# Second-layer product of the first 512 tokens placed among the last tiles of the first stage

## The diff under test

The last block of the first stage gets its own list, `TAIL`. Besides the steps that it had, it holds all 8 steps of the product for the first half: five `x2` steps stand between `hidden` steps of tiles 22 and 23, three behind the last `hidden`. Their `ln_hi` and `ln_lo` stand further ahead in the same list. The reads of half 0 are queued ahead of `TAIL` and wait for the end of tile 20 (`s_hidden` at 21); those of half 1 are queued behind the fifth store, ahead of the last one, and wait for that store instead of for the end of the stage. Half 0 is read into `ln_even` at 32 KB (where the operands of even blocks lay), half 1 into `ln_odd` at 80 KB (where one buffer of the transposed tiles lay), later odd halves into 62 KB. Two weight buffers of the third stage change places, and some waits follow the new places.

```diff
--- before.py
+++ after.py
@@ -168,6 +168,30 @@
         ("hidden", 2, 3), ("expo", 7), ("rsum", 7),
         ("values", 6), ("load_attn", 10), ("norm", 1), ("neg_max", 2), ("probs", 7), ("place_q", 9),
 )
+TAIL = (
+        ("hidden", 21, 0), ("x_hi", 30), ("x_lo", 30),
+        ("probs_t", 31),
+        ("hidden", 21, 1), ("expo1", 20), ("tr", 19), ("spread", 31),
+        ("hidden", 21, 2), ("solu", 20),
+        ("values", 31), ("square", 20),
+        ("hidden", 22, 0), ("x_hi", 31), ("stats", 20), ("ln_hi", 0, 0), ("x_lo", 31), ("ln_hi", 0, 1), ("ln_lo", 0, 0),
+        ("hidden", 21, 3), ("ln_hi", 0, 2), ("ln_lo", 0, 1), ("ln_hi", 0, 3), ("ln_lo", 0, 2),
+        ("hidden", 22, 1), ("norm", 20), ("neg_max", 21),
+        ("hidden", 22, 2), ("ln_lo", 0, 3), ("expo1", 21), ("tr", 20),
+        ("x2", 0, 0), ("solu", 21), ("square", 21),
+        ("hidden", 22, 3), ("ln_hi", 0, 4), ("stats", 21), ("ln_lo", 0, 4),
+        ("x2", 0, 1), ("neg_max", 22), ("expo1", 22),
+        ("x2", 0, 2), ("norm", 21), ("solu", 22), ("ln_hi", 0, 5), ("tr", 21), ("square", 22),
+        ("hidden", 23, 0), ("ln_lo", 0, 5), ("ln_hi", 0, 6), ("stats", 22),
+        ("x2", 0, 3), ("ln_lo", 0, 6), ("norm", 22),
+        ("hidden", 23, 1), ("ln_hi", 0, 7), ("tr", 22),
+        ("x2", 0, 4), ("ln_lo", 0, 7),
+        ("hidden", 23, 2),
+        ("hidden", 23, 3),
+        ("x2", 0, 5), ("neg_max", 23), ("expo1", 23),
+        ("x2", 0, 6), ("solu", 23), ("square", 23),
+        ("x2", 0, 7), ("stats", 23), ("norm", 23), ("tr", 23),
+)
 OF_UNIT = ("scores", "shift", "expo", "rsum", "probs", "probs_t", "spread", "values", "x_hi", "x_lo", "load_attn", "place_q")
 
 
@@ -185,28 +209,33 @@
     add(*START)
 
 
-    for t in range(1, BLOCKS + 1):
+    def with_stores(step):
+        add(step)
+        if step[0] == "tr" and step[1] % GROUP == GROUP - 1:
+            add(("store_ln", step[1] // GROUP))
+            if step[1] // GROUP == HALVES - 2:
+                for c in range(4):
+                    add(("load_ln", 1, c))
+
+    for t in range(1, BLOCKS - 1):
         for kind, offset, *rest in BLOCK_STEPS:
             if kind in OF_UNIT and t * HEAD_PAIRS + offset < UNITS:
                 add((kind, t * HEAD_PAIRS + offset))
-            elif kind not in OF_UNIT and t * TILES + offset < NT:
-                add((kind, t * TILES + offset, *rest))
-                if kind == "tr" and (t * TILES + offset) % GROUP == GROUP - 1:
-                    add(("store_ln", (t * TILES + offset) // GROUP))
+            elif kind not in OF_UNIT:
+                with_stores((kind, t * TILES + offset, *rest))
             if t <= 2 and (kind, offset) in (("expo", 5), ("expo", 7)):
                 i = KM + 2 * (t - 1) + (offset == 7)
                 add(("w1_hi", i), ("w1_lo", i))
-        if t == BLOCKS - 1:
-            for c in range(4):
-                add(("load_ln", 0, c))
+    for c in range(4):
+        add(("load_ln", 0, c))
+    for step in TAIL:
+        with_stores(step)
 
 
     for h in range(HALVES):
         for k in range(K1):
-            add(("ln_hi", h, k), ("ln_lo", h, k), ("x2", h, k))
-            if h == 0 and k == 0:
-                for c in range(4):
-                    add(("load_ln", 1, c))
+            if h >= 1:
+                add(("ln_hi", h, k), ("ln_lo", h, k), ("x2", h, k))
             if k == 3 and h >= 1:
                 for m in range(KM):
                     add(("stage_x2", h - 1, m))
@@ -281,13 +310,15 @@
 
     q_raw = [at(f"q_raw{i}", (202 + 1.5 * i) * KB, [P, BLOCK]) for i in range(2)]
 
-    ln_blk = [at(f"ln_blk{i}", (46 + 16 * i) * KB, [P, K1, HALF]) for i in range(2)]
+    ln_even = at("ln_even", 32 * KB, [P, K1, HALF])
+    ln_odd = [at(f"ln_odd{i}", x * KB, [P, K1, HALF]) for i, x in enumerate((80, 62))]
+    ln_blk = [ln_odd[min(h // 2, 1)] if h % 2 else ln_even for h in range(HALVES)]
     ln_op = [[at(f"ln_op{s}_{x}", (166 + 4 * s + 2 * i) * KB, [P, HALF], f32r) for i, x in enumerate(("hi", "lo"))]
              for s in range(RING)]
     x2_stage = [at(f"x2_stage{i}", x * KB, [P, KM, HALF]) for i, x in enumerate((193, 182))]
 
 
-    W2_KB = (0, 32, 48, 62, 134, 148, 162, 176)
+    W2_KB = (0, 48, 32, 62, 134, 148, 162, 176)
     w2 = [[at(f"w2_{j}_{x}", (W2_KB[j] + 7 * i) * KB, [P, 7, 2, P], f32r) for i, x in enumerate(("hi", "lo"))]
           for j in range(PAIRS2)]
     w2_raw = [at(f"w2_raw{i}", x * KB, [P, 7, QUARTER]) for i, x in enumerate((176, 183, 127, 120))]
@@ -422,16 +453,17 @@
             def load_ln(h, c):
                 if h == 0:
                     sp.wait_ge(s_w_lo, W1_PIECES)
-                    if c == 3:
-                        sp.wait_ge(s_tr, NT)
+                    sp.wait_ge(s_hidden, TILES * (BLOCKS - 1))
                 elif h == 1:
-                    sp.wait_ge(s_hidden, NT)
-                    sp.wait_ge(s_probs_t, UNITS)
-                else:
+                    sp.wait_ge(s_ln_out[0], 64 * HALVES // 2)
+                else:
+                    if h == 3:
+                        sp.wait_ge(s_hidden, NT)
+                        sp.wait_ge(s_probs_t, UNITS)
                     sp.wait_ge(s_ln_lo, K1 * (h - 2) + 2 * c + 2)
                 sp.wait_ge(s_ln_out[h % 2], 64 * (h // 2 + 1))
                 rows = ln_dram[h].rearrange("r (a k) n -> (r a) k n", k=K1)
-                sp.dma_start(ln_blk[h % 2][:, 2 * c:2 * c + 2, :], rows[:, 2 * c:2 * c + 2, :]).then_inc(s_ln_in[h % 2][c], 16)
+                sp.dma_start(ln_blk[h][:, 2 * c:2 * c + 2, :], rows[:, 2 * c:2 * c + 2, :]).then_inc(s_ln_in[h % 2][c], 16)
 
             def store_x2(h):
                 sp.wait_ge(s_x2_copy, KM * (h + 1))
@@ -845,10 +877,10 @@
                 r = K1 * h + k
                 act.wait_ge(s_ln_in[h % 2][k // 2], 16 * (h // 2 + 1))
                 if r < RING:
-                    act.wait_ge(s_values, UNITS)
+                    act.wait_ge(s_values, UNITS - 2)
                 else:
                     act.wait_ge(s_x2, r - RING + 1)
-                copy(ln_op[r % RING][0][:, :], ln_blk[h % 2][:, k, :]).then_inc(s_ln_hi, 1)
+                copy(ln_op[r % RING][0][:, :], ln_blk[h][:, k, :]).then_inc(s_ln_hi, 1)
 
             def stage_x2(h, m):
                 if m == 0:
@@ -863,7 +895,8 @@
                     for k in range(2):
                         act.wait_ge(s_t_out[k], 64)
                 elif j == 1:
-                    act.wait_ge(s_hidden, NT)
+                    act.wait_ge(s_tr, NT)
+                    act.wait_ge(s_w_lo, W1_PIECES)
                 elif j == 2:
                     act.wait_ge(s_ln_lo, K1 * (HALVES - 1))
                 elif j == 3:
@@ -887,6 +920,7 @@
                     act.wait_ge(s_hidden, NT)
                 else:
                     act.wait_ge(s_tr, NT)
+                    act.wait_ge(s_ln_lo, K1 * 2)
                     for i in range(2):
                         act.wait_ge(s_ln_out[i], 64 * HALVES // 2)
                 copy(x2_op[o][0][:, :, :], op_raw[min(b, 1)][o % op_slots(b)][:, :, :]).then_inc(s_op_hi, 1)
@@ -1132,7 +1166,7 @@
             def ln_lo(h, k):
                 r = K1 * h + k
                 ve.wait_ge(s_ln_hi, r + 1)
-                rest(ln_op[r % RING][1][:, :], ln_blk[h % 2][:, k, :], ln_op[r % RING][0][:, :]).then_inc(s_ln_lo, 1)
+                rest(ln_op[r % RING][1][:, :], ln_blk[h][:, k, :], ln_op[r % RING][0][:, :]).then_inc(s_ln_lo, 1)
 
             def w2_sum(j):
                 a21, a11, a12, a22, s1, s2, s4 = (w2_raw[W2_BUFFER[j]][:, q, :] for q in range(7))
```

## The program it belongs to

```python
# q, k, v: (4, 8, 768, 64); chunks of 32 tokens attend to 8 memory rows and 16 + 32 + 8 own rows
a = softmax(q_c @ [mem_k, k_window].T / 8);  attn = a @ [mem_v, v_window]
x = attn.transpose(0, 2, 1, 3).reshape(3072, 512)
h = x @ w_in                                   # 512 -> 1024
sm = exp(h - h.max(-1)) / (exp(h - h.max(-1)).sum(-1) + 1e-9)
solu = h * sm
ln = (solu - solu.mean(-1)) / sqrt(var(solu) + 1e-6) * g_ln
x2 = ln @ w_out                                # 1024 -> 512
g = leaky_relu(x2 @ w_in2, 0.01)               # 512 -> 2048
out = g @ w_out2                               # 2048 -> 512
```

## Where the time went without the edit

| | |
|---|---|
| time, 3 runs | median 860.04 us (858.68 to 864.19) |
| profiled execution | 860.89 us, span 859.1 us |
| mean granted TensorE clock | 0.986 |
| TensorE matmul busy | 812.4 us, 95% of the span |
| VectorE busy | 545.1 us, 63% |
| ScalarE busy | 454.1 us, 53% |
| GpSimd busy | 114.2 us, 13% |
| DMA | 156.63 MB, mean 182 GB/s |

### One profiled run, no edit

How to read it: one execution, slowest core, us unless ns; L and a number is a source line. 1 busy time by engine, 2 the same in 40 slices (tenths; PEclk the granted TensorE clock), 3 DMA queues, 4 the chain that set the end, 5 groups by cost and what they waited for, 6 DMA issues and landing times.

```text
span 859.1 us, 13067 instructions
## 1 busy us (share of the span) xinstructions
PE 812.4 (95%) x4860; PEld 661.9 (77%) x4860; DVE 545.1 (63%) x899; ACT 454.1 (53%) x729; POOL 114.2 (13%) x268
## 2 busy tenths in 40 slices
PE   8988889798939999999999999999989999999998
PEld 7766667686728888888888888888767888888886
DVE  6778788676742227452655243555678889769875
ACT  3567667574751334534556445656554554555443
POOL 3354546344330000000000000000000000000000
PEclk9999999899978999999999999999999999999999
DMA  9638675837339577724758467644780570174001
GB/s 338 214 131 238 214 193 176 244 132 190 74 100 274 191 264 252 244 98 172 240 201 295 147 211 257 220 170 159 279 296 25 199 266 26 51 269 146 26 1 73
DMA packets 79887, 156.63 MB, mean 182 GB/s; under 512 B 6224, under 2 KB 35024, under 8 KB 79824
## 3 DMA queue, kind: packets, MB, share of 16 engines
q1 hardware_dynamic: 79824, 155.81, 54.6%
HBM read 99.16 MB, written 56.62 MB: 181 GB/s over the span
## 4 chain that ended last, share of the span: by engine, by line
PE 67%; DVE 2%; DMA 2%; ACT 1%; issue 1%; POOL 1%; SPq 1%; POOLq 0%; ACTq 0%; DVEq 0%
PE hid_a L665 14%; PE hid_b L665 13%; PE scores_a L665 12%; PE attn_ps L665 12%; PE scores_b L665 8%; PE probs_ps L665 6%; DMA g_blk<-g_scratch 1%; DMA g_scratch<-g_out 1%; ACT u L830 1%; DVE ring_lo L1058 1%; DVE g_blk L1195 0%; ACT e L825 0%; DVE lnT L1116 0%; DVE u L1105 0%; SPq L525 0%
## 5 line engine op out<-in xcount | busy, mean ns | idle before, releaser
L791 ACT ACTIVATE ring_hi<-g_blk 128x512 fp32r<-128x512 f32 x168 | 105.9, 632 | 110.9 <-PE hid_b L665 40.7
L1058 DVE TENSOR_TENSOR ring_lo<-g_blk,ring_hi 128x512 fp32r<-128x512 f32 x168 | 115.5, 690 | 36.2 <-ACT ring_hi L791 33.0
L926 ACT ACTIVATE g_out<-g_out 128x512 f32<-128x512 f32 x72 | 45.4, 630 | 91.5 <-DVE g_out L1174 60.2
L1058 DVE TENSOR_TENSOR ln_op_lo<-ln_blk,ln_op_hi 128x512 fp32r<-128x512 f32 x48 | 32.4, 688 | 47.6 <-ACT ln_op_hi L791 47.6
L791 ACT ACTIVATE ln_op_hi<-ln_blk 128x512 fp32r<-128x512 f32 x48 | 29.7, 628 | 59.8 <-PE attn_ps L665 36.2
L665 PE MATMUL hid_b<-ring_hi,w_hi 128*128 128x512 f32 x128 | 50.3, 393 | 2.9 <-DVE ring_lo L1058 2.9
L665 PE MATMUL hid_b<-ring_hi,w_lo 128*128 128x512 f32 x128 | 49.9, 390 | 0.0
L830 ACT ACTIVATE u<-u,shift,gain 128x1024 f32<-128x1024 f32 x24 | 29.8, 1242 | 38.0 <-POOL shift L1353 38.0
L665 PE MATMUL hid_b<-ring_lo,w_hi 128*128 128x512 f32 x128 | 49.9, 390 | 0.0
L1116 DVE STREAM_TRANSPOSE lnT<-u 128x1024 f32<-128x1024 f32 x24 | 29.7, 1239 | 27.6 <-ACT u L830 27.6
L665 PE MATMUL hid_a<-w_in_hi,xT_hi 128*128 128x512 f32 x96 | 41.2, 429 | 4.8 <-DVE u L1105 2.8
(11 more groups left out here) (206 smaller groups left out, 2198.2 us busy)
## 6 DMA issues: line engine op xcount, KB each, us to landing
attn_buf<-kv_in SPq DMA_DIRECT2D x32, 768.0 KB, 5.5
g_scratch<-g_out SPq DMA_DIRECT2D x96, 256.0 KB, 2.4
g_blk<-g_scratch SPq DMA_DIRECT2D x48, 512.0 KB, 7.4
ln_scratch<-lnT SPq DMA_DIRECT2D x24, 512.0 KB, 7.6
ln_blk<-ln_scratch SPq DMA_DIRECT2D x24, 512.0 KB, 7.5
w_raw<-w_in SPq DMA_DIRECT2D x16, 512.0 KB, 4.4
q_raw<-q_in SPq DMA_DIRECT2D x32, 192.0 KB, 5.3
x_scratch<-x_stage SPq DMA_DIRECT2D x6, 1024.0 KB, 5.4
```

What stands on the lines that cost most here:

```text
L791: return act.activation(dst, src, ACT.Copy)
L926: act.activation(x, x, ACT.Prelu, alpha=0.01).then_inc(s_g[q], 1)
L1058: return ve.tensor_tensor(dst, x, hi.bitcast(f32), ALU.subtract)
```

## Timing with the edit

Run time went down by 1.1%.

| | before | changed |
|---|---|---|
| time, 4 runs each | median 859.63 us (858.68 to 864.19) | median 850.62 us (849.84 to 851.78) |
| ratio of the runs | | 0.9886, 95% interval 0.9857 to 0.9915 |
| profiled execution, its own time / span | 860.89 / 859.1 us | 851.78 / 850.0 us |
| mean granted TensorE clock | 0.986 | 0.987 |

The change makes the kernel 1.1% faster: some 9.8 us by the ratio, 9.0 by the medians. The prediction, 848 us (844.5 to 853.5), was right in direction, and the measured time lies in its range, but the gain was forecast at 12 us.

The account below looks back on a forecast made before the run. TensorE was taken to bound the kernel: 14.9 us of hole and 2 us of half clock, less 4 us still idle, is nearly 13 us; less 1 us for crowding and late reads, 848 us, between 844.5 and 853.5.

Parts of the forecast that it names:

- The hole and its cause, the last tile's tail: Border of first and second stage: TensorE idles 14.90 us, as ScalarE makes the first `x2` operands behind the last norm.
- A step takes 2.6 us: Moved product steps: at 46 matmuls in 10 us, five delay the last `hidden` by 13 us, three behind fill 7.8.
- Half 1 (the second 512 tokens) can start 12 us after the last `hidden`: Border after the change: the last tile's chain gets shorter; 12 us less 7.8 leaves about 4 us idle.
- the clock: Behind the old hole TensorE starts at half clock, 1.2 GHz, losing some 2 us, which were counted as gain.
- 1 us off for crowding and late reads: Among the tiles: split work crowds ScalarE and VectorE, and reads of half 0 land a little late; costs 1 us.
- The gain should reach the end: Later stages: they are bound by TensorE, so the gain of the border should carry through to the total time.
- The way to the other side: Tiles 21 to 23: late half 0 reads hold up ScalarE, TensorE idles between tiles, 862 us; no separate chance given.

Follow-up runs that it names:

- third kernel: The changed kernel with the reads of the first 512 tokens queued behind the fifth store instead of ahead of the last block: 860.37 us, ratio 0.9991.

## Looking back

### Why the prediction was right in direction and 2 us too high in its gain

The main cause of the gain: TensorE, which bounds the kernel, idled 14.90 us at the border between the first and second stage and now idles 3.15 us there. ScalarE works in order and made the first operands of the second stage only behind the last tile's norm; now the whole product of the first 512 tokens is done while the last three tiles go through their products, exponential, SoLU and norm, so that only the second 512 tokens have to wait for the last tile. From a fixed step ahead of the border to the end of the second 512 tokens it took 72.3 us before and 61.6 after.

Point by point:

- The hole and its cause, the last tile's tail: right. With the early reads but the product steps in their old place the kernel took 864.2 us, 0.4% more than before, so the order of the steps brings the gain (2.5 us of that time comes from the new order of the last tile's own steps, which without product steps lengthens the hole to 17.4 us). With the reads of the second 512 tokens queued late, it took 866.1 us with TensorE idle for 19.13 us, and with those of the first 512 tokens late 860.4 us, so the early reads are what lets the order pay.
- "A step takes 2.6 us": 2.72, as matmuls are 0.227 us apart; the 46 matmuls read from a window of 10 us are those that touch it, and only 44 start in it. Five steps put the last `hidden` matmul off until 257 us (256 forecast), and three behind it filled 8.2 us (7.8 forecast).
- "Half 1 (the second 512 tokens) can start 12 us after the last `hidden`": 11.5 us. The forecast that the last exponential would no longer wait behind the norm of the tile before came true: it follows its maximum at once. So 3.15 us were left idle, where 4 were forecast.
- The term that was mis-sized is the clock. The prediction booked the 2 us of half clock behind the old hole as won and charged nothing behind the 4 us that it expected to remain. The clock fell in those 3.15 us too, and the first 14.5 matmuls behind them ran at 0.427 us in place of 0.227: 2.9 us, more than the old hole had cost. The sum with it is 14.9 + 1.9 - 3.15 - 2.9 = 10.75 us, and the distance fell by 10.7. With the 3.15 us filled by 15 matmuls whose result nobody reads, the clock stayed up and the kernel took 847.3 us, the distance 2.9 us less. In the kernel before, 64 such matmuls in its hole took 1.9 us off the stretch behind it (859.0 us against 861.2 in all). That the gain was missed by no more than 2 us is in part luck: the idle time came out 0.85 us shorter than forecast and the crowding half a microsecond cheaper, which hid a part of the missing 2.9 us.
- "1 us off for crowding and late reads": the reads were in time, and the wait seen is 0.45 us. But the crowding is real and is hidden by product steps that stand in the right place: with all eight behind the last tile, tile 21's exponential started 2 us later than before, and TensorE waited 1.60 us. The engine that was crowded is not one of the two named, but GpSimd: beside the early splits on VectorE one of its small steps for the norm took 1.40 us in place of 0.34, and ScalarE, done with its own splits, idled 2.19 us for the result.
- "The gain should reach the end": it did. The end of the second 512 tokens came 9.9 us earlier in the first pair of profiles and the span was 9.1 us shorter; most of the difference is one wait of 0.95 us for an operand of a later stage, where the kernel before had one of 0.2 us and a second profile of the changed kernel one of 0.4. Why it varies is open.
- The way to the other side (862 us, by reads of the first 512 tokens that land too late) was rightly priced: with those reads made late it took 860.4 us, with TensorE idle for 8.22 us between the tiles. In the change itself ScalarE did not wait for them.

What the change left on the table is seen in how it divides the eight steps. Five of them stand ahead of the last `hidden` step, where they put off the tail and cover none of it; all that steps in that place were seen to cover is the wait of 1.60 us between the tiles. With two, three, four and five steps behind it, TensorE idled 5.87, 3.15, 0.43 and 0 us at the border. With five behind, the kernel took 844.7 us, ratio 0.981 (0.9792 to 0.9828), about 6 us better than the changed kernel; four behind (one step moved from the change) was as good, at 845.8 us on another chip, ratio 0.9798. Between these two nothing is settled.

### What to carry to other kernels

Before moving work into a hole, write down the latency chain that makes it and count the moved work only where it runs beside that chain; what stands ahead of the chain's first input delays the chain and covers none of it. Leave no remainder: where a pause of 14.9 us is cut to 3 us, look at the granted clock behind the new one and charge the slow matmuls again, as the last bit of idling may cost double. Where an engine takes its work in the order of the list, earlier operands need reads that are queued early too: the new order with late reads of the second 512 tokens took 866.1 us, the early reads in the old order 864.2, against 861.2 before and 850.6 with both.

### What the runs showed of the hardware

Behind an idle stretch of 14.90 us, TensorE ran at half clock for 4 us (about 9 matmuls of 512 columns), behind one of 3.15 us for 6 us (14.5 matmuls) in one profile and 5.7 us in another, and in a third kernel, behind an equal 3.15 us, not at all. Behind the other long pauses of these kernels, 5.87, 8.22, 17.40 and 19.13 us, it was 4.8, 5.7, 4.4 and 4.8 us. So the stretch at half clock did not grow with the pause, the length of a pause alone does not say what it costs, and a short pause can cost more clock than a long one. What decides in the case of 3.15 us is open. A pause of 0.43 us cost none, nor did one of 1.60 us.

One of GpSimd's small steps for the norm (`var<-sq_sum,inv_sum`, 128x1) took longer only beside VectorE's `ln_lo`, which reads two 128x512 operands from SBUF: it took 1.39 to 1.40 us there (0.44 and 0.96 where it lay beside `ln_lo` in part) and 0.34 to 0.35 us beside other work of VectorE (`TENSOR_REDUCE`, `STREAM_TRANSPOSE`) or none. The times on GpSimd are rough, but ScalarE, which waits for the result, started 2.2 us later.
